# Attention with three score banks in turn, maxima copied out of PSUM, and a new order at the entry to the experts

## The diff under test

Turned scores, sums, turned maxima and hashes now take banks 4, 5 and 7 in turn, in the order in which TensorE makes them; each use waits until the reader of the use three places before is done. ScalarE copies the turned maxima to `mrow`, and VectorE multiplies them from there. On ScalarE `high_parts` moves from the start of the odd heads to the end of the even ones, and `weights_scaled` from the second key tile to behind the third. At the end of the dense layer and the entry to the experts TensorE, VectorE and ScalarE do the same work in a new order: among it, `turn_first` comes after `turn_ln`, the last logits and ranks move relative to the first slot's `up`, and `got_x2` of the last tile stands before the first relu. On VectorE the copies of logits and the bookkeeping of a token group go inside `soft`, after its maximum (not shown). The rest of the diff declares semaphores, the tile `mrow` and the banks of the ranks.

```diff
@@ -322,6 +323,39 @@
             n = (TILES * h + j) % 2
             return PS[:, 2 * n:2 * n + 2, 0:HALF]
 
+        def ring():
+
+            uses = [("turned", 0)]
+            for h in range(HEADS):
+                for kt in range(KT):
+                    uses += [("score", h, kt, 0), ("score", h, kt, 1)]
+                    if kt == 2:
+                        uses += [("sums", h - 1)] * (h > 0) + [("turned", h + 1)] * (h + 1 < HEADS)
+                if h % 2 == 0 and h // 2 + 2 < PAIRS:
+                    uses.append(("hash", h // 2 + 2))
+            return uses + [("sums", HEADS - 1)]
+
+        place_in_ring = {use: n for n, use in enumerate(ring())}
+        ring_uses = ring()
+
+        def bank_of(*use):
+
+            return RING_BANKS[(place_in_ring[use] + 2) % 3]
+
+        def ring_free(eng, *use):
+
+            if place_in_ring[use] < 3:
+                return
+            kind, n, *rest = ring_uses[place_in_ring[use] - 3]
+            if kind == "score":
+                eng.wait_ge(s_exp, 2 * (KT * n + rest[0]) + rest[1] + 1)
+            elif kind == "sums":
+                eng.wait_ge(s_sum, n + 1)
+            elif kind == "turned":
+                eng.wait_ge(s_mr, n + 1)
+            else:
+                eng.wait_ge(s_bits, n + 1)
+
         def set_of(h):
 
             return h % SETS, slice(h % 2 * D, (h % 2 + 1) * D), h // SETS
...
@@ -510,8 +544,8 @@
 
             def turn_maxima(h):
                 pe.wait_ge(s_mm, h + 1)
-                wait(pe, s_sum, h - 1)
-                m = pe.transpose(PS[0:TILES, RB, 0:P], mm_[:, h % 2 * TILES:(h % 2 + 1) * TILES], ident)
+                ring_free(pe, "turned", h)
+                m = pe.transpose(PS[0:TILES, bank_of("turned", h), 0:P], mm_[:, h % 2 * TILES:(h % 2 + 1) * TILES], ident)
                 m.then_inc(s_mt, 1)
 
             def products(h, kt):
@@ -523,9 +557,10 @@
                 at_k = slice(kt * P, (kt + 1) * P)
                 for g in range(2):
                     at_g = slice(g * HALF, (g + 1) * HALF)
-                    wait(pe, s_exp, 2 * (KT * h + kt) + g - 1)
-                    mm(PS[:, STB + g, 0:HALF], B1[t][0:ROWS, at_k], A1[t][0:ROWS, at_g], start=True, stop=False)
-                    mm(PS[:, STB + g, 0:HALF], B2[t][:, at_k], A2[t][:, at_g],
+                    bank = bank_of("score", h, kt, g)
+                    ring_free(pe, "score", h, kt, g)
+                    mm(PS[:, bank, 0:HALF], B1[t][0:ROWS, at_k], A1[t][0:ROWS, at_g], start=True, stop=False)
+                    mm(PS[:, bank, 0:HALF], B2[t][:, at_k], A2[t][:, at_g],
                        start=False, stop=True).then_inc(s_st, 1)
 
             def values(h, kts):
@@ -543,10 +578,9 @@
             def sums(h):
 
                 pe.wait_ge(s_acc, (KT - 1) * (h + 1))
-                pe.wait_ge(s_bits, min(PAIRS, 2 + h // 2 + 1))
-                pe.wait_ge(s_mc, min(HEADS, h + 2))
+                ring_free(pe, "sums", h)
                 for g in range(2):
-                    m = mm(PS[g * D:(g + 1) * D, RB, 0:HALF], cst[:, C_ONE:C_ONE + D],
+                    m = mm(PS[g * D:(g + 1) * D, bank_of("sums", h), 0:HALF], cst[:, C_ONE:C_ONE + D],
                            acc[h % 2][:, g * HALF:(g + 1) * HALF], start=True, stop=True)
                 m.then_inc(s_rb, 1)
 
@@ -589,8 +623,8 @@
                             turn_maxima(h + 1)
                 values(h, (0, 1, 2))
                 if h % 2 == 0 and h // 2 + 2 < PAIRS:
-                    pe.wait_ge(s_mc, h + 2)
-                    hashes(h // 2 + 2, RB)
+                    ring_free(pe, "hash", h // 2 + 2)
+                    hashes(h // 2 + 2, bank_of("hash", h // 2 + 2))
             hidden(1, 1, 0, True)
             sums(HEADS - 1)
             values(HEADS - 1, (3, 4, 5))
@@ -634,7 +668,7 @@
                 if g < 2:
                     pe.wait_ge(m_xtev, GROUPS[g][1] + 1)
                 else:
-                    pe.wait_ge(m_evD, NT)
+                    pe.wait_ge(*((m_u, NT), (m_x2, NT))[g - 2])
                 mm(rank_at(g)[:, 0:(n + 1) * E], ones, incl[:, LEAD - 1:LEAD + n, :], start=True, stop=False)
                 mm(rank_at(g)[:, 0:n * E], tri, ohp[:, LEAD:LEAD + n, :], start=False, stop=True).then_inc(r_pe, 1)
 
...
@@ -673,32 +708,29 @@
                 b = n % 2
                 if 0 < n < NT - 1:
                     hidden(n + 1, 1 - b, 0, False)
-                if n == NT - 1:
-                    turn_first()
                 if 0 < n < NT - 1:
                     turn_x2(n - 1, 1 - b)
                 turn_ln(n, b, n == 0)
                 if n == NT - 1:
+                    turn_first()
                     turn_x2(n - 1, 1 - b)
+                    ranks(2)
                     pe.wait_ge(w_low, 1)
                     up(0, 0, 0, range(2))
-                    pe.wait_ge(w_low, 2)
-                    up(0, 0, 0, range(2, KB))
                 if n < NT - 1:
                     hidden(n + 1, 1 - b, 1, n == 0)
                 if n == GROUPS[0][1] + 1:
                     ranks(0)
                 if n == GROUPS[1][1] + 1:
                     ranks(1)
-                if n > 0:
+                if 0 < n < NT - 1:
                     logits(n - 1, 1 - b)
-                if n == NT - 1:
-                    ranks(2)
                 if n == 0:
                     pe.wait_ge(s_fin, HEADS)
                 if n < NT - 1:
                     project(n, b, range(FB))
             project(NT - 1, 1, range(FB))
+            logits(NT - 2, 0)
 
             def turn_rows(s, c, first):
                 pe.wait_ge(x_ld[c], 8 * s + 16 - 8 * c)
...
@@ -740,12 +774,14 @@
                 pe.wait_ge(w_ready, 4 * e + ready)
                 return place
 
+            turn_x2(NT - 1, 1)
+            pe.wait_ge(w_low, 2)
+            up(0, 0, 0, range(2, KB))
+            logits(NT - 1, 1)
             up(0, 1, 0, range(2))
-            turn_x2(NT - 1, 1)
+            ranks(3)
             up(0, 1, 0, range(2, KB))
-            logits(NT - 1, 1)
             turn_h(0, True)
-            ranks(3)
             pe.wait_ge(w_low, 3)
             down(0, 0, 0, True, range(4))
             pe.wait_ge(w_low, 4)
@@ -823,9 +859,9 @@
 
             def place_maxima(h):
 
-                dve.wait_ge(s_mt, h + 1)
+                dve.wait_ge(s_mr, h + 1)
                 dve.tensor_tensor(A1[h % SETS][MAXROW:ROWS, :].rearrange("p (j q) -> p j q", j=TILES),
-                                  PS[0:TILES, RB, 0:P].unsqueeze(1).broadcast_to([TILES, TILES, P]),
+                                  mrow[h % 2][0:TILES, :].unsqueeze(1).broadcast_to([TILES, TILES, P]),
                                   ident[0:TILES, 0:TILES].unsqueeze(2).broadcast_to([TILES, TILES, P]),
                                   ALU.mult).then_inc(s_mc, 1)
 
...
@@ -1100,6 +1144,7 @@
                     marks(2)
                     spreads(2)
                     shifts(3)
+            x2_turned(NT - 2, 0)
             ranked(2)
             finds(2)
             scales(3)
@@ -1107,6 +1152,7 @@
             low_half(2, 0)
             low_half(2, 1)
             low_half(3, 0)
+            got_logits(NT - 2)
             x2_turned(NT - 1, 1)
             low_half(3, 1)
             got_logits(NT - 1)
@@ -1231,13 +1277,19 @@
                 if h > 0 and g == 0:
                     act.wait_ge(s_pv, 2 * h - 1 if kt < 3 else 2 * h)
                     act.wait_ge(s_acc, (KT - 1) * (h - 1) + max(kt, 1))
-                fn(PT[:, kt, g, 0:HALF], PS[:, STB + g, 0:HALF], ACT.Exp, scale=SCALE).then_inc(s_exp, 1)
+                fn(PT[:, kt, g, 0:HALF], PS[:, bank_of("score", h, kt, g), 0:HALF], ACT.Exp, scale=SCALE).then_inc(s_exp, 1)
 
             def sums_out(h):
 
                 act.wait_ge(s_rb, h + 1)
                 wait(act, s_fin, h)
-                fn(rec, PS[:, RB, 0:HALF], ACT.Copy, bias=EPS).then_inc(s_sum, 1)
+                fn(rec, PS[:, bank_of("sums", h), 0:HALF], ACT.Copy, bias=EPS).then_inc(s_sum, 1)
+
+            def maxima_out(h):
+
+                act.wait_ge(s_mt, h + 1)
+                wait(act, s_mc, h - 1)
+                fn(mrow[h % 2][0:TILES, :], PS[0:TILES, bank_of("turned", h), 0:P], ACT.Copy).then_inc(s_mr, 1)
 
             def high_parts(p):
                 act.wait_ge(ld_r[p % 2], 32 * (p // 2) + 32)
@@ -1282,27 +1334,30 @@
             for h in range(2):
                 fill_2(act, h, 1)
             high_parts(1)
+            maxima_out(0)
             act.wait_ge(s_g, 16)
             act.wait_ge(s_ones, SETS + 1)
 
             for h in range(HEADS):
                 weights_of(h, 0, 0)
                 weights_of(h, 0, 1)
-                if h % 2 == 1 and h // 2 + 2 < PAIRS:
-                    high_parts(h // 2 + 2)
                 weights_of(h, 1, 0)
                 weights_of(h, 1, 1)
-                weights_scaled(h)
                 weights_of(h, 2, 0)
                 weights_of(h, 2, 1)
+                weights_scaled(h)
```

(52 more changed lines are left out.)

## The computation

```python
# attention: 2 x 8 heads of 768 rows of 64
mask = q_bucket[:, :, :, None] == k_bucket[:, :, None, :]      # buckets: 6 sign bits of q @ proj, k @ proj
scores = np.where(mask, scale * np.matmul(q, k.transpose(0, 1, 3, 2)), -1000000000.0)
scores = scores - np.max(scores, axis=-1, keepdims=True)
attn = np.exp(scores)
attn = attn / (np.sum(attn, axis=-1, keepdims=True) + 1e-09)
x = np.matmul(attn, v)                                         # -> 1536 tokens x 512
# dense layer (512 -> 1024 -> 512)
h = x @ w_in
solu = h * softmax(h)
x = (layer_norm(solu) * g_ln) @ w_out
# mixture of 8 experts, one expert for each token
e_idx = np.argmax(x @ w_gate, axis=1)
for e in range(8):
    mask = e_idx == e
    ye = np.maximum(x[mask] @ w1[e], 0.0) @ w2[e]
    out[mask] = gate_w[mask, None] * eom[mask, e, None] * ye
```

## Baseline

| what | before |
|---|---|
| time, median of 3 runs | 635.11 us (634.82 to 636.43) |
| the profiled execution: time / span | 635.33 us / 633.5 us |
| TensorE busy | 582.5 us, 92% of the span |
| VectorE busy | 388.0 us, 61% |
| ScalarE busy | 286.2 us, 45% |
| GpSimd busy | 228.8 us, 36% |
| share of the chain that ended last: TensorE / ScalarE / VectorE | 82% / 4% / 3% |

### Profiler output for the unedited kernel

The page is one execution under the profiler, slowest core; times in us unless marked ns, Lnnn a source line. Parts: engine busy times, 40 slices in busy tenths (PEclk is TensorE's granted clock), DMA queues, the critical chain, the costliest instruction groups (busy, mean ns, idle before and its releaser), DMA issues.

```text
span 633.5 us, 9797 instructions
## 1 busy us (share of the span) xinstructions
PE 582.5 (92%) x2896; PEld 436.8 (69%) x2897; DVE 388.0 (61%) x626; ACT 286.2 (45%) x446; POOL 228.8 (36%) x164
## 2 busy tenths in 40 slices
PE   2789999999999999999999999967999999999983
PEld 0565565565655656788888887855888888888862
DVE  3756787887878736545457677664655564664420
ACT  1254555466554654232544436433446455455310
POOL 4277788887988774100010302110010010001010
PEclk9998999999999999999999999968999999999997
DMA  6798485966859730999000205547665665572100
GB/s 186 162 245 222 124 235 151 266 160 188 226 145 260 255 113 0 305 370 353 6 0 1 84 1 177 157 144 238 192 218 176 200 250 192 182 243 90 33 6 32
DMA packets 49146, 104.32 MB, mean 165 GB/s; under 512 B 7501, under 2 KB 10445, under 8 KB 49104
## 3 DMA queue, kind: packets, MB, share of 16 engines
q1 hardware_dynamic: 41536, 91.57, 46.7%
q10 hardware_dynamic: 5328, 5.91, 3.8%
q0 software_dynamic: 2240, 6.31, 2.6%
HBM read 52.15 MB, written 32.62 MB: 134 GB/s over the span
## 4 chain that ended last, share of the span: by engine, by line
PE 82%; ACT 4%; DMA 4%; DVE 3%; issue 3%; SPq 2%; ACTq 1%; POOL 0%; DVEq 0%; POOLq 0%
PE PS L539 10%; PE PS L527 6%; PE PS L666 5%; PE PS L668 5%; PE PS L667 5%; PE PS L726 5%; PE PS L728 4%; PE PS L727 4%; PE PS L507 4%; PE PS L528 4%; PE PS L612 3%; PE PS L570 3%; PE PS L572 3%; PE PS L571 3%; PE PS L614 3%; PE PS L613 3%
## 5 line engine op out<-in xcount | busy, mean ns | idle before, releaser
L1234 ACT ACTIVATE at_PT<-PS 128x384 f32<-128x384 f32 x192 | 84.6, 491 | 99.6 <-PE PS L528 99.0
L1498 POOL TENSOR_TENSOR at_acc<-at_acc,at_PT 128x768 f32<-128x768 f32 x64 | 107.9, 1685 | 11.9 <-ACT at_PT L1234 6.5
L814 DVE TENSOR_REDUCE sb_nm<-PS 128x1 f32<-128x768 f32 x96 | 90.1, 955 | 22.3 <-PE PS L507 19.4
L1164 DVE TENSOR_TENSOR at_W<-at_raw,at_W 128x2048 f32 (+1 forms) x28 | 63.0, 2288 | 42.5 <-ACT at_W L1323 40.2
L1557 POOL DMA_INDIRECT out<-at_yb,sb_to x16 | 15.8, 985 | 188.0 <-DVE at_yb L1176 188.0
L527 PE MATMUL PS<-at_A,at_B 102*128 102x384 f32 x192 | 75.2, 392 | 8.1 <-ACT at_PT L1234 8.1
L539 PE MATMUL PS<-at_PT,at_V 128*64 128x385 f32 x384 | 69.9, 498 | 2.3 <-ACT at_PT L1234 2.3
L1323 ACT ACTIVATE at_W<-at_raw 128x2048 f32 (+1 forms) x32 | 59.8, 1907 | 23.1 <-issue 23.1
L528 PE MATMUL PS<-at_A,at_B 128*128 128x384 f32 x192 | 66.7, 347 | 0.0
L835 DVE RECIPROCAL at_rec<-at_rec 128x128 f32<-128x128 f32 x48 | 42.9, 927 | 38.2 <-ACT at_rec L1240 38.2
L507 PE MATMUL PS<-at_B,at_A 76*128 76x384 f32 x192 | 57.3, 387 | 6.8 <-DMA at_B<-at_HB 4.8
(11 more groups left out here) (168 smaller groups left out, 1090.4 us busy)
## 6 DMA issues: line engine op xcount, KB each, us to landing
at_raw<-w SPq DMA_DIRECT2D x32, 1024.0 KB, 6.0
rows_by_expert<-at_blank SPq DMA_DIRECT2D x5, 2570.0 KB, 24.2
rows_by_expert<-at_empty SPq DMA_DIRECT2D x4, 1542.0 KB, 7.4
at_A<-at_H SPq DMA_DIRECT2D x32, 192.0 KB, 2.7
rows_by_expert<-at_empty SPq DMA_DIRECT2D x11, 514.0 KB, 4.9
at_B<-at_H SPq DMA_DIRECT2D x28, 192.0 KB, 3.6
at_stg<-w_solu SPq DMA_DIRECT2D x16, 256.0 KB, 4.2
at_XS<-rows_by_expert ACTq DMA_DIRECT2D x16, 256.0 KB, 2.6
```

The costliest lines, as they stand in the source:

```text
L814: dve.tensor_reduce(nm[:, col:col + 1], slot(h, j), AX.XY, ALU.max, negate=True).then_inc(s_nm, 1)
L1234: fn(PT[:, kt, g, 0:HALF], PS[:, STB + g, 0:HALF], ACT.Exp, scale=SCALE).then_inc(s_exp, 1)
L1498: pool.tensor_tensor(total, PT[:, 0, :, 0:HALF] if kt == 1 else total, PT[:, kt, :, 0:HALF], ALU.add).then_inc(s_acc, 1)
```

## Timing with the edit

The edit cost 5.1% of the run time.

The kernel after takes 667.39 us (median of 4 runs, 665.85 to 667.62) against 635.1 us before: a ratio of 1.0507, with a 95% interval of 1.0491 to 1.0522. It is 32 us slower.

What follows compares the result with a forecast made beforehand. In attention TensorE was taken as busiest, but held up by exponentials and, at each head's end, the previous head's division. Attention about -3 us and experts' entry -2 us took 635.1 to about 630; predicted 630.5 us, 8 in 10 between 623 and 637.

Steps and rivals of the forecast that it cites:

- the three banks in turn: Attention: three score banks in turn remove TensorE's short waits for exponentials, some 0.35 us before the sums of each head.
- late sums: Attention: scaling before the sums' copy starts division about 0.75 us later; ordinary heads some 0.4 us longer, about +4 us.
- High parts and short score waits: Attention's odd heads: high parts move to where ScalarE idles, score waits of 8.1 us mostly go; counted -6 us.
- The entry to the experts: Entry to the experts: new order takes half of TensorE's 6.1 us of waits, less a later first turn: -2 us.
- The strongest way to the other side: Attention: fifteen heads lengthen by 0.75 us, 11 us; high parts only move their wait; 640 us; chance of slower 0.21.

Runs made afterwards that it cites:

- both orders mended: Kernel after with hash_bits ahead of the last two maxima on VectorE and weights_scaled back between second and third key tile on ScalarE: 628.88 us, 0.9898 times the kernel before.

## Afterwards

### Why the prediction was wrong

The forecast was 630.5 us, about 5 us faster; the kernel took 667.4 us, 32 us slower. What went wrong is in the main not a term of the sum but two costs that were not in it: a wait of the scores for the hash's reader, and a slower step of VectorE that spreads the maxima.

**The main cause: scores wait for the hash bits (27.4 us).** The step that failed is the one that read the three banks in turn as pure relief for the scores and put the cost of sharing them with the hash at nothing, without a reason. A bank in turn is only as free as its slowest reader. The hash of the next pair now sits between two scores, and its reader on VectorE stands behind four maxima and the step that combines them; in the kernel before the reader stood at the same place in VectorE's order, but no score used its bank. Each of six heads waits about 3 us there, 18.3 us in all, and after the wait TensorE runs for 5.5 us at a granted clock of 0.50, so that one such head takes 5.2 us longer. With only the reading of the hash bits moved ahead of the last two maxima the kernel took 640.04 us: 27.4 of the 32.3 us were gone. The slow reading has a second root: the step that combines the maxima, directly ahead of it, took 1.35 to 1.47 us in those six heads, where it met work of GpSimd (in five of them the subtractions that the new place of the high parts brings there), and 0.17 us in the kernel before. So some 1.2 us of each wait of 3 us may be due to that; no run separates it.

**The second missing term: the maxima copied to SBUF.** The prediction didn't price the copy of the turned maxima to SBUF, and so left VectorE's spreading of them over the operand of the scores at the 0.95 us of before. With its first input in SBUF instead of PSUM it takes 2.28 us at the median, because it meets GpSimd's adds; with those adds cut short it took 0.95 us again. The copy alone, put into the kernel before, cost 8.8 us (644.08 us). In the kernel after, cutting GpSimd's adds short gave back 16.0 us (651.41 us), an upper bound, because it also takes work from GpSimd. The costs overlap, so the 27.4 us, these and the late sums add up to more than the loss.

**Late sums: the mechanism was right, the size was too small.** The prediction said that scaling a weight piece ahead of the copy of the sums delays the division by about 0.75 us, 0.4 us net in an ordinary head, 4 us in all. (It took 144.16, where the copy of the sums starts, for its end, which is 144.67; nothing in the sum hangs on that.) From the last score of the third key tile to the copied sums it was 1.95 us before and is 2.54 us after, so the delay is 0.6 us; with the scaling put back in the kernel with the hash bits read first it is 1.9 to 2.1 us in most heads. Putting the scaling back was worth 5.1 us in the kernel after and 11.2 us once the hash bits are read first (640.04 to 628.88 us). Part of that larger sum is not the delay: the earlier division lets the spreading of the maxima start just ahead of an add's end in every second head, where it takes 0.95 us instead of 2.27. From one division to the next those intervals fell by 1.5 us, the others only by 0.4.

**High parts and short score waits: borne out in the waits, and buried.** The prediction expected the scores' waits for exponentials, 8.1 us in 11 waits, mostly to go. They went: with the hash bits read first one wait of 3.4 us is left. But in the kernel after the same odd heads wait 18.3 us for the hash instead. With the hash bits and the scaling in better places the whole change is 1% faster than the kernel before (628.88 us, ratio 0.9898), so something of the listed gains is there, in an order of work that was not the one under test. From one division to the next the intervals in which the high parts were made took 14.3 us in the kernel before and 13.6 us in that one, the others 12.5 and 12.2 us. No run separates the third bank from the new place of the high parts, so the 6 us that the prediction counted for the latter stay unproven.

**The entry to the experts: the waits shrank, the gain is not settled.** The prediction took 2 us net from the new order there. The wait for the second relu fell from 3.0 to 0.7 us, that for the low half of the turned hidden rows from 3.1 to 2.5 us. From the first low-half product of the dense layer's second matrix to the end the kernel before took 377.0 us and the kernel after 374.0 us; but the kernel before with only the maxima copied, whose order there is the old one, took 374.7 us. Three more kernels with the new order took 373.6 to 374.0 us. By these traces the new order is worth somewhere between 0.7 and 3.4 us, and no run isolated it.

**The strongest way to the other side** was named as late sums in full and high-part waits moved to the head's start, 640 us. It looked at ScalarE alone. VectorE's order of work, on which the release of a score's bank now hangs, was not followed.

### What to carry to other kernels

When tiles of several kinds share a ring of PSUM banks, write down for each kind which engine frees it and what stands ahead of that reader in the engine's own order: the ring moves at the pace of the latest reader, and a reader that cost nothing in a bank of its own can stop TensorE in a shared one. Where a copy out of PSUM is planned, look at who else works at the same time: an instruction of VectorE with both inputs in SBUF competed with GpSimd here, one with an input in PSUM did not. Price an idle stretch of TensorE with the slow clock behind it: here 3.0 us of waiting cost 5.2 us.

### What the runs showed of the hardware

An instruction of VectorE with two SBUF inputs and a GpSimd addition did not run side by side: in these rows the later one took longer by what the earlier one still had to run, less some 0.15 us. Timeline of the kernel after:

```profile
138.49 1.68 POOL L1555 TENSOR_TENSOR at_acc<-at_acc,at_PT 128x768 f32<-128x768 f32 x1
138.71 2.28 DVE L863 TENSOR_TENSOR at_A<-at_mrow,sb_cst 6x768 fp32r<-6x768 f32 x1
...
140.32 2.21 POOL L1555 TENSOR_TENSOR at_acc<-at_acc,at_PT 128x768 f32<-128x768 f32 x1
```

The addition that started first (138.49) took its usual 1.68 us, to 140.17; the spreading of the maxima, started at 138.71, ended at 140.99, 0.82 us after that; and the next addition, started at 140.32, took 2.21 us instead of 1.68. Even the combining of six maxima for each row, which usually takes 0.17 us, took 1.36 us when a subtraction of GpSimd ran (144.73 to 146.09, while that pair of subtractions ended at 146.07). So it matters how much of the earlier one is left: with both orders mended the spreading that began at 109.54, 0.11 us before an addition ended, ended 0.84 us after that end and so took no longer than alone. With its input in PSUM the same spreading took 0.949 to 0.951 us in all 16 heads of the kernel before, in 15 of them beside running work of GpSimd:

```profile
149.53 1.68 POOL L1498 TENSOR_TENSOR at_acc<-at_acc,at_PT 128x768 f32<-128x768 f32 x1
149.57 0.95 DVE L827 TENSOR_TENSOR at_A<-PS,sb_cst 6x768 fp32r<-6x768 f32 x1
```

The Trainium skill has this in SBUF — State Buffer, section "Who interferes with whom": a VectorE instruction with two SBUF inputs contends with a GpSimd instruction that reads SBUF, over a port pair that is an exclusive lock, and the order of issue decides which of the two is blocked. The traces here agree, in 2.28 against 0.95 us.

The granted clock fell to 0.50, the lower level (1.2 GHz), after a wait of 3.0 us in which TensorE did nothing, and stayed there for a stretch of 5.5 us with TensorE busy; in the kernel with the hash bits read first it was 1.00 through the same part of a head.
